# Low parts of three first-layer blocks made by VectorE from PSUM, not by GpSimd from raw copies

## The edit

In the second and third pass the low parts of G11, G22 and G12 are made by VectorE, as max(PSUM block, 0) minus the high part, once ScalarE has made its raw copy of that block. GpSimd no longer makes them and goes on with its four sums. The low part of G12 stands behind VectorE's first four second-layer reads. VectorE's low parts count on `gl_done`, and TensorE waits for that count before it overwrites the first layer's banks and before the second layer's first product. `wait_alone` is a wait followed by an increment of a semaphore.

```diff
--- before.py
+++ after.py
@@ -914,15 +914,9 @@
                 def low(a, x):
                     return pool.tensor_tensor(g_block(s, 1, a), x, f(g_block(s, 0, a)), ALU.subtract)
 
-                wait_alone(pool, raw_done, V * 4 + 1)
-                low(G11, r11)
-                wait_alone(pool, raw_done, V * 4 + 2)
-                low(G22, r22)
                 wait_alone(pool, raw_done, V * 4 + 3)
                 if final(p, e, s):
-                    low(G3, r21)
-                    pool.wait_ge(raw_done, V * 4 + 4)
-                    low(G12, r12).then_inc(s_split, 1)
+                    low(G3, r21).then_inc(s_split, 1)
                     return
                 combine(G3, r11, r21, ALU.subtract)
                 combine(G1, r21, r22, ALU.add)
@@ -931,7 +925,7 @@
                 wait_alone(pool, sums_done, V * 4 + 3)
                 wait_alone(pool, raw_done, V * 4 + 4)
                 combine(G4, r12, g_raw(s, G2), ALU.subtract)
-                low(G12, r12).then_inc(raw_free, 1)
+                pool.sem_inc(raw_free, 1)
                 wait_alone(pool, s_hi, V * 2 + 1)
                 for a in (G3, G1, G2):
                     low(a, g_raw(s, a))
@@ -1144,9 +1138,8 @@
 
                 F = fold_number(p, e, s)
                 wait_alone(pe, e_back[s % 2], fetched(p, e, s) * 16 + 16)
-                if isinstance(F, int) and F == 0:
-                    pe.wait_ge(gl_done, 4 * UNITS)
-                else:
+                wait_alone(pe, gl_done, 4 * UNITS + F * 3)
+                if not (isinstance(F, int) and F == 0):
                     wait_alone(pe, raw_done, F * 4)
 
             def folded_product(k, t, unit):
@@ -1156,6 +1149,7 @@
                 if k == 0 and t == 0:
                     wait_alone(pe, f_back[s % 2], fetched(*unit) * 16 + 16)
                     wait_alone(pe, s_split, F + 1)
+                    wait_alone(pe, gl_done, 4 * UNITS + F * 3 + 3)
                 if k == 0 and t < 2:
                     if isinstance(F, int) and F == 0:
                         pe.wait_ge(z_free, UNITS * TH)
@@ -1186,6 +1180,7 @@
                 if j == 0:
                     pe.wait_ge(f_back[s % 2], fetched(PASSES - 1, E - 1, s) * 16 + 16)
                     pe.wait_ge(s_split, F + 1)
+                    pe.wait_ge(gl_done, 4 * UNITS + F * 3 + 3)
                 if j == 2:
                     pe.wait_ge(q_read, F * 15 - 15 + after_read(4, 1))
                 for n, a in enumerate(blocks):
@@ -1900,6 +1895,11 @@
                     if unit and t < 2:
                         read(i, t, unit)
 
+                def low(ps, a, n):
+                    wait_alone(dve, raw_done, F * 4 + n)
+                    dve.scalar_tensor_tensor(out=g_block(s, 1, a), in0=ps, scalar=0.0, in1=f(g_block(s, 0, a)),
+                                             op0=ALU.max, op1=ALU.subtract).then_inc(gl_done, 1)
+
                 def operands(*ks):
                     if turn is not None:
                         for k in ks:
@@ -1932,16 +1932,23 @@
                         complete(old[0], t)
                 operands(1, 2)
                 later(5, 6)
+                low(at6, G11, 1)
                 dve.wait_ge(p_done, V * OPS + 6)
                 dve.tensor_tensor(at7, at7, u2[:, :], ALU.add).then_inc(c21_out, 1)
+                low(at1, G22, 2)
                 dve.wait_ge(p_done, V * OPS + 7)
                 dve.tensor_tensor(at5, at5, u2[:, :], ALU.add).then_inc(c12_out, 1)
                 if unit:
-                    reads_of_two(unit)
-
-            def reads_of_two(unit):
-
-                for some in ((0, 1), (2,), (3, 4)):
+                    for t in range(2):
+                        part(0, t)
+                        part(1, t)
+                low(at5, G12, 4)
+                if unit:
+                    reads_of_two(unit, 1)
+
+            def reads_of_two(unit, after):
+
+                for some in ((0, 1), (2,), (3, 4))[after:]:
                     for t in range(2):
                         for i in some:
                             read(i, t, unit)
```

## The computation

```python
out = np.zeros((N, D), dtype=np.float32)   # N = 2304, D = 512, E = 8 experts
for e in range(E):
    h = np.maximum(x @ w1[e], 0.0)         # w1[e]: 512 x 1024
    ye = h @ w2[e]                         # w2[e]: 1024 x 512
    out += P[:, e:e + 1] * ye
```

## Where the time went without the edit

| | before |
|---|---|
| time, median of 3 | 2010.08 us (2008.27 to 2013.45) |
| the profiled execution's own time | 2009.96 us |
| its span | 2008.1 us |
| TensorE (PE) busy | 1993.2 us, 99% |
| VectorE (DVE) busy | 1476.6 us, 74% |
| GpSimd (POOL) busy | 1429.2 us, 71% |
| ScalarE (ACT) busy | 817.2 us, 41% |

### Profiler output for the unedited kernel

One profiled execution on the slowest core, in us unless ns is written; L12 is line 12 of the kernel. 1 busy time (PEld: TensorE's weight loads), 2 busy tenths in 40 slices (PEclk: granted clock), 3 DMA queues, 4 the chain that ended last, 5 costly groups with the idle time before them and its releaser, 6 DMA issues.

```text
span 2008.1 us, 43288 instructions
## 1 busy us (share of the span) xinstructions
PE 1993.2 (99%) x13573; PEld 1916.8 (95%) x13573; DVE 1476.6 (74%) x3127; ACT 817.2 (41%) x1762; POOL 1429.2 (71%) x1740
## 2 busy tenths in 40 slices
PE   9999999999999999999999999999999999999999
PEld 7999999999989999999989999999999999999998
DVE  6776877756587777777777777777778777777777
ACT  6665655545334333333343333333333333333332
POOL 5454554565589998999967777777797777777774
PEclk9999999999999999999999999999999999999999
DMA  5443443322378788878888656656667666666664
GB/s 154 111 128 106 128 111 104 105 69 85 132 267 298 289 311 316 302 288 308 315 300 321 260 223 255 255 222 262 247 233 275 258 224 265 244 227 260 245 234 164
DMA packets 131988, 446.91 MB, mean 223 GB/s; under 512 B 27936, under 2 KB 61216, under 8 KB 119584
## 3 DMA queue, kind: packets, MB, share of 16 engines
q1 hardware_dynamic: 131584, 445.14, 61.0%
q10 hardware_dynamic: 288, 0.30, 0.1%
HBM read 323.24 MB, written 122.16 MB: 222 GB/s over the span
## 4 chain that ended last, share of the span: by engine, by line
PE 96%; DVE 1%; DMA 1%; issue 0%; ACT 0%; SPq 0%; DVEq 0%; ACTq 0%
PE bank L1107 35%; PE bank L1178 24%; PE bank L1237 12%; PE bank L1040 10%; PE bank L1047 10%; PE bank L1031 2%; PE bank L993 1%; PE bank L1013 1%; PE bank L1005 1%; DMA kept<-fhl 1%; PE bank L989 1%; PE bank L963 1%; PE bank L1194 0%; DMA fw<-in_moe_w_dram 0%; PE bank L1257 0%
## 5 line engine op out<-in xcount | busy, mean ns | idle before, releaser
L1107 PE MATMUL bank<-xh,ehl 128*128 128x384 f32 x2688 | 734.5, 336 | 3.8 <-issue 2.4
L1107 PEld LDWEIGHTS bank<-xh,ehl 128*128 128x128 f32 x2688 | 490.1, 188 | 9.3 <-issue 4.6
L1107 PE MATMUL bank<-xl,ehl 128*128 128x384 f32 x1344 | 450.0, 335 | 0.0
L1870 DVE SCALAR_TENSOR_TENSOR z_half<-bank,gate,z_half 128x256 f32<-128x256 f32 (+1 forms) x555 | 317.3, 572 | 52.7 <-PE bank L1178 39.8
L782 POOL TENSOR_TENSOR wl<-stage,wh 128x256 fp32r<-128x256 f32 x256 | 204.8, 821 | 134.6 <-ACT wh L1311 133.2
L1178 PE MATMUL bank<-fhl,accr 128*128 128x256 f32 x2016 | 261.4, 282 | 0.3 <-DVE z_half L1870 0.3
L1178 PEld LDWEIGHTS bank<-fhl,accr 128*128 128x128 f32 x2016 | 256.4, 190 | 0.9 <-issue 0.8
L1107 PEld LDWEIGHTS bank<-xl,ehl 128*128 128x128 f32 x1344 | 252.8, 188 | 1.1
L1178 PE MATMUL bank<-fhl,gs 128*128 128x256 f32 x1953 | 253.5, 282 | 0.1
L1178 PEld LDWEIGHTS bank<-fhl,gs 128*128 128x128 f32 x1953 | 247.6, 190 | 1.3 <-issue 0.3
L1870 DVE SCALAR_TENSOR_TENSOR z_rest<-bank,gate,z_rest 128x256 f32<-128x256 f32 x366 | 224.2, 613 | 29.4 <-PE bank L1178 28.4
(11 more groups left out here) (157 smaller groups left out, 3806.6 us busy)
## 6 DMA issues: line engine op xcount, KB each, us to landing
ehl<-kept SPq DMA_DIRECT2D x64, 1792.0 KB, 8.9
fhl<-kept SPq DMA_DIRECT2D x64, 1792.0 KB, 7.7
kept<-ehl SPq DMA_DIRECT2D x32, 1792.0 KB, 7.9
kept<-fhl SPq DMA_DIRECT2D x32, 1792.0 KB, 6.7
stage<-in_moe_w_in_dram SPq DMA_DIRECT2D x64, 256.0 KB, 2.5
stage<-in_moe_w_out_dram SPq DMA_DIRECT2D x64, 256.0 KB, 2.6
fw<-in_moe_w_dram SPq DMA_DIRECT2D x32, 512.0 KB, 6.1
ew<-in_moe_w_dram SPq DMA_DIRECT2D x32, 256.0 KB, 2.8
```

What stands on the lines that cost most here:

```text
L1107: done = pe.matmul(ps, w[r][:, a, kc, :], x[:, b, kc, :], start=(first and kc == 0 and w is eh and x is xh), stop=(kc == 1 and w is el), s ...
L1870: dve.scalar_tensor_tensor(out=z, in0=ps, scalar=weight, in1=z, op0=ALU.mult, op1=ALU.add).then_inc(q_read, 1)
```

## Forecast, written ahead of the run

TensorE was taken to bound the second and third pass. Zero gain from GpSimd, 0 to 6 us of late-read stalls and some 1 us for waits gave a likeliest +1.5 us: 2011.5 us, range 2006 to 2020 us.

## Measured

Change in run time: +1.5%.

The changed kernel takes 2041.57 us (median of 4 runs, 2034.9 to 2051.98), the kernel before 2011.76 us beside it: a ratio of 1.0149 with a 95% interval of 1.012 to 1.0178, 30 us slower. The profiled execution is the slowest of the four, with a span of 2049.8 us.

The account below looks back on a forecast made before the run.

Parts of the forecast that it names:

- GpSimd's relief: Second and third pass: about 3.1 us per unit less GpSimd work, off TensorE's path, so the gain is zero.
- VectorE's added work: Second and third pass: three operations of about 0.55 us, 1.7 us per unit, fit in VectorE's idle time on average.
- late read: VectorE's read for TensorE's 34th of 42 products ends near 1405.8, not 1405.58: 0 to 0.1 us per unit, 0 to 6 us.
- The strongest way to slower: The late read stalls TensorE by 0.2 us in each of 63 units: +13 us, 2023 us; slower by over 0.3%: 0.25.
- the sum: Whole kernel: late-read stalls of 0 to 6 us plus some 1 us for TensorE's waits, likeliest +1.5 us, 2011.5 us.
- TensorE's two added waits: Two more waits per unit in TensorE's queue may lengthen the loop's "issue" gaps by 0.1 us, some 1 us in all.
- The gap of 0.23 us: "Issue" gap at a loop boundary, the only break between TensorE's back-to-back products in the stretch shown.

## Looking back

### Why the prediction was wrong

The prediction was 2011.5 us, no change, with 2006 to 2020 us as its range; 2041.57 us was measured, against 2011.76 us.

**GpSimd's relief is worth nothing: right.** Its 188 us less of busy time became waits for ScalarE's copies, in the even units alone 108.6 us where there had been 56.6. TensorE uses GpSimd's results one unit later.

**VectorE's added work fits and its late read costs 0 to 0.1 us per unit: right.** VectorE's last low part was to make one of its reads late, which TensorE needs for the 34th of 42 matmuls. The 42 second-layer matmuls of a unit take 5.09 us instead of 5.03, and where the chain of waits shows the break it stands before the 34th, the one foreseen. With the change's VectorE work kept and its other costs taken away, the kernel took 2015.86 us against 2010.79 us, a ratio of 1.0021 (1.0009 to 1.0034). In the traces of these two, the 61 units of the second and third pass took 918.3 against 915.2 us, 3.1 us or 0.05 us per unit, and the means of all their executions differ by 3.0 us. The other 2 us of the 5 come from medians that fall in different groups of executions: both kernels have some that are about 5 us longer. The strongest way to slower that was named, a stall of 0.2 us in each unit from the late read, did not happen in the change. It does happen (0.28 us per unit, 2017.18 us against 2005.3 us) when the last low part is made two reads later.

**The step that failed is the sum: it had data waits, nothing for VectorE's added instructions, and 1 us for TensorE's.** The change adds 36 instructions to each turn of VectorE's loop (266 to 302) and 16 to TensorE's (545 to 561), and these cost some 25 of the 30 us.

**The main cause is VectorE's code, which the prediction didn't have.** At 302 instructions the loop of the second pass is fetched again at every turn. VectorE stands for 2.5 to 4.4 us at each of five turns with nothing to wait for, 4 or 5 instruction packets of 8 KB are fetched per turn, and TensorE runs out of free banks and then loses clock (0.83 on average in such a stretch of 20 us). Moving the same code by 45 instructions, with 45 idle increments ahead of it and nothing else changed, brought the time from about 2041.6 to 2026.6 us: 15 us. Each of these is the median of four executions, spread over 17 and 11 us. Putting idle semaphore increments into the kernel before, in the number of the change's VectorE instructions, brought 2029.9 us, with the same gaps and no work added. Moving by 80 took the gaps from the second pass to the third, at 2039.55 us. This had been forecast: a loop of 302 instructions is fetched again where it touches four stretches of 128 instructions, and not where it touches three. TensorE loses more than it waits: the five units across the turns took 98.5 us, where they take 77.7 us with the code moved by 45, 21 us less, and its waits for VectorE's reads there sum to only 12.5 us. The lower clock fits the rest.

The Trainium skill, page "Runtime: NRT & Kernel Launch", section "Instruction fetch mechanics", says that a taken branch whose target isn't in the engine's window of code makes a fetch that execution waits for. The trace agrees, with its packets at the turns and VectorE's 2.5 to 4.4 us. The page also gives the window as two pages of 256 instructions; by these runs the unit that decides is 128 on VectorE, the size of an 8 KB packet at the 64 bytes per instruction that the page "Vector Engine (DVE) Microarchitecture Reference" gives in section 1.2.

**The second cause is TensorE's two added waits, mis-sized.** They were priced at 0.1 us per loop turn, some 1 us in all. With the late read's small part they cost 0.26 us per unit: a gap at the turn of 0.50 us instead of 0.23, and away from the turn the opening six matmuls at 1.22 to 1.30 us, where before they took 1.05 to 1.19. Without them four units took 60.1 us instead of 61.1, so 0.24 of the 0.26 us are theirs. Taking them out of the changed kernel alone brought 2032.22 instead of 2041.57 us, and out of the one with its code moved by 45 2015.86 instead of 2026.62 us: 9 and 11 us. The gap of 0.23 us read before the prediction was the sign that TensorE's queue had nothing in hand there, and it was taken for a small constant; with 60 instructions fewer in each turn of TensorE's loop that gap is gone.

15 us for the code's place, 11 us for the waits and 5 us that remain make the 30 us by medians. The split between code and rest isn't exact. In the traces, over 61 units, the three are 21.3, 11.5 and 3.1 us, and the profiled execution of the changed kernel, the slowest of its four, lost another 5.2 us to one slow sum of VectorE near the end of the first pass, in code that the change doesn't touch. Traces of other kernels have that stall too, and what causes it is open.

### What to carry to other kernels

When a change moves work between engines, count the instructions that it adds to each engine's loop, waits, increments and count arithmetic included, and price them on the bounding engine's queue. If a gap of "issue" already stands at the loop's turn, expect instructions added to that engine to cost time and removed ones to give it back: here 16 more per turn cost about 1 us per turn, and writing that engine's waits plainly, 60 fewer, gave 0.6 us per turn and 2002.47 us, better than either kernel. A long loop can be fetched again at each turn depending on where it stands in the code, so compare variants by their instruction packets at the turns before believing that the work itself is slow, and try idle instructions ahead of the loop. When medians of a few executions differ by a few microseconds, compare the same stretch of the traces as well: a single stall elsewhere, 5.2 us here, can be as large as the effect.

### What the runs showed of the hardware that was not expected

- The same loop of 302 VectorE instructions has no code fetches at the turns at some positions and 4 or 5 packets with a gap of 2.5 to 4.8 us at others. Moving it by 45 or 80 instructions switches this; moving it by 144 doesn't.
- A wait that is long satisfied isn't free on TensorE. Two doubled ones per unit made four units 0.6 us longer (60.6 against 60.0 us), and 7 us in the kernel's median (2019.51 against 2012.53 us).
- A gap of a few microseconds on VectorE that leaves TensorE idle is followed by a lower clock on TensorE. The profiled execution of the changed program ran at a mean granted clock of 0.994, with its code moved by 45 at 0.999.
- One VectorE sum of 128x256 can take 5.1 to 5.8 us instead of 0.41 to 0.99 us, once in an execution, and TensorE loses 3 to 6 us by it. Six of the twelve traces have it, and nothing here shows why.
